# Four terms of one group's attention sum added by accumulating transfers

## What was changed

For group 1 alone, VectorE keeps the seven products (tap 0 into one sum, tap 1 into a second sum that lies in `raw`, taps 2 to 6 into the two halves of `term` in turn). GpSimd issues four accumulating transfers, which add taps 2 and 4 to the first sum and taps 3 and 5 to the second. VectorE adds tap 6 to the first sum. TensorE turns the two sums in place of three sources. Before a half of `term` is written again, VectorE waits for the transfer that reads it. The load of the next window waits for the seven products in place of the adding steps.

```diff
-        ATTENTION_1_BEFORE = {2: (0, 1), 3: (1, 4), 4: (4, 6), 5: (6, 11)}
+        ATTENTION_1_BEFORE = {2: (0, 1), 3: (1, 4), 4: (4, 5), 5: (5, 8)}
...
+        second_sum = raw[:, :, :].rearrange("p m n -> p (m n)")[:, 0:TG * D].rearrange("p (t d) -> p t d", t=TG)
+        TERMS_1 = (attn[:, :, :], second_sum, term[:, 0, :, :], term[:, 1, :, :],
+                   term[:, 0, :, :], term[:, 1, :, :], term[:, 0, :, :])
+
+        def attention_1(part):
+
+            for m in range(*part):
+                if m in (4, 5):
+                    nc.vector.wait_ge(added[m % 2], 16)
+                if m == 6:
+                    nc.vector.wait_ge(added[0], 32)
+                if m < K:
+                    attention_mul(nc.vector, 1, m, TERMS_1[m], TG, 0, TG).then_inc(term_1_done, 1)
+                else:
+                    nc.vector.wait_ge(term_1_done, K)
+                    nc.vector.tensor_tensor(attn[:, :, :], attn[:, :, :], term[:, 0, :, :],
+                                            ALU.add).then_inc(attn_1_summed, 1)
+
+        def add_terms_1(eng):
+
+            sums = (attn[:, :, :], second_sum)
+            for k in range(2, K - 1):
+                eng.wait_ge(term_1_done, k + 1)
+                if k >= 4:
+                    eng.wait_ge(added[k % 2], 16)
+                eng.dma_start(sums[k % 2].rearrange("p t d -> p (t d)"), TERMS_1[k].rearrange("p t d -> p (t d)"),
+                              accum_op=ALU.add).then_inc(added[k % 2], 16)
...
-            sp.wait_ge(attn_step, STEPS_1)
+            sp.wait_ge(term_1_done, K)
...
             pool.wait_ge(zeroed, 2)
+            add_terms_1(pool)
...
-                        attention(1, TG, (a, b))
+                        attention_1((a, b))
...
-                sources = (term[:, 1, :, :], attn[:, :, :], term[:, 0, :, :])
-                for m, src in enumerate(sources):
-                    pe.wait_ge(attn_step, STEPS_1 - 2 + m)
+                for m, src in enumerate((second_sum, attn[:, :, :])):
+                    if m == 0:
+                        pe.wait_ge(added[1], 32)
+                    else:
+                        pe.wait_ge(attn_1_summed, 1)
...
-                            begin, end = m + part + t == 0, m == 2 and part == 1 and t == TG - 1
+                            begin, end = m + part + t == 0, m == 1 and part == 1 and t == TG - 1
```

More of the change, by code:

```diff
@@ L198, in build @@
         attn_ready = sem("attn_ready")
+        term_1_done = sem("term_1_done")
+        added = [sem(f"added{a}") for a in range(2)]
+        attn_1_summed = sem("attn_1_summed")
         sum_step = sem("sum_step")
@@ L342, in build @@
         STEPS = 2 * K - 2
-        STEPS_1 = STEPS - 1
         SHUFFLES = 16 * 24
@@ L347, in attention @@
         def attention(g, row0, part=(0, 2 * K - 1)):
-            before = (g - 1) * STEPS - (0 if isinstance(g, int) and g == 1 else STEPS - STEPS_1)
+            before = (g - 2) * STEPS
             total = attn[:, :, :]
```

## What the kernel has to compute

```python
w = softmax(weight_gen, axis=-1)                  # (2, 4096, 8 heads, 7 taps)
x_unf = x_pad[:, arange(S)[:, None] + arange(7)]  # six tokens of padding in front
x = einsum('bshk,bskhg->bshg', w, x_unf).reshape(8192, 192)
h = x @ moe_w_in                                  # 192 -> 2048
x = (relu(h) ** 2) @ moe_w_out                    # 2048 -> 192
h = x @ moe2_w_in
out = (h * sigmoid(1.702 * h)) @ moe2_w_out
```

## Baseline

| what | value |
|---|---|
| median of three runs | 1124.14 us |
| profiled execution, its time | 1124.35 us |
| its span in the trace | 1122.6 us |
| TensorE matmuls, busy | 1117.2 us (100%) |
| VectorE, busy | 720.3 us (64%) |
| ScalarE, busy | 675.5 us (60%) |
| GpSimd, busy | 2.9 us (0%) |
| chain that ended last, share of TensorE | 98% |
| DMA engines' busy share, 30 to 40 us | 0.76 |
| the same, 40 to 50 us | 0.15 |

### Its profile

How to read it: one execution, slowest core, us unless ns; L and a number is a source line. 1 busy time by engine, 2 the same in 40 slices (tenths; PEclk the granted TensorE clock), 3 DMA queues, 4 the chain that set the end, 5 groups by cost and what they waited for, 6 DMA issues and landing times.

```text
span 1122.6 us, 25698 instructions
## 1 busy us (share of the span) xinstructions
PE 1117.2 (100%) x9995; PEld 931.2 (83%) x9995; DVE 720.3 (64%) x879; ACT 675.5 (60%) x747; POOL 2.9 (0%) x9
## 2 busy tenths in 40 slices
PE   8999999999999999999999999999999999999999
PEld 7988888888888888888888888888888888888888
DVE  7885684846758467584665947658475684845433
ACT  8865655656565555665556565565664656656574
POOL 1000000000000000000000000000000000000000
PEclk9999999999999999999999999999999999999999
DMA  6410101010010100101001010010101101000001
GB/s 201 150 64 20 42 8 45 14 49 14 6 43 14 49 14 9 43 12 49 14 11 43 9 49 14 13 44 7 48 14 26 35 6 46 14 14 15 1 5 27
DMA packets 79233, 36.49 MB, mean 33 GB/s; under 512 B 58156, under 2 KB 75948, under 8 KB 79080
## 3 DMA queue, kind: packets, MB, share of 16 engines
q1 hardware_dynamic: 78458, 35.45, 11.7%
q10 hardware_dynamic: 750, 0.70, 0.2%
HBM read 24.30 MB, written 6.29 MB: 27 GB/s over the span
## 4 chain that ended last, share of the span: by engine, by line
PE 98%; DVE 1%; ACT 0%; DMA 0%; issue 0%; DVEq 0%; ACTq 0%; SPq 0%
PE hidden L1038 40%; PE acc L1049 20%; PE acc L1057 20%; PE acc L1053 10%; PE hidden L1042 5%; PE acc L1124 1%; PE hidden L1113 1%; PE acc L971 0%; DMA probs<-weight_gen 0%; PE acc L1199 0%; DVE gate L331 0%; PE acc L1168 0%; PE hidden L1117 0%; DVE term L331 0%; ACT win L304 0%
## 5 line engine op out<-in xcount | busy, mean ns | idle before, releaser
L1038 PE MATMUL hidden<-xin,win 64*128 64x512 f32 x3968 | 683.2, 386 | 0.4 <-DVE wout L320 0.4
L1049 PE MATMUL acc<-g_hi,wout 64*128 64x512 f32 x1984 | 528.9, 386 | 0.0
L1038 PEld LDWEIGHTS hidden<-xin,win 64*128 64x128 f32 x3968 | 462.4, 184 | 77.5 <-DVE wout L320 0.8
L748 DVE TENSOR_TENSOR g_lo<-gate,g_hi 128x1024 fp32r<-128x1024 f32 x255 | 312.3, 1225 | 231.6 <-ACT g_hi L569 226.5
L1049 PEld LDWEIGHTS acc<-g_hi,wout 64*128 64x128 f32 x1984 | 365.0, 184 | 38.6
L1053 PE MATMUL acc<-g_lo,wout 64*128 64x512 f32 x992 | 304.2, 386 | 0.0
L1057 PE MATMUL acc<-g_lo,wout 64*128 64x512 f32 x992 | 304.2, 386 | 0.0
L1057 PE MATMUL acc<-g_hi,wout 64*128 64x512 f32 x992 | 303.9, 386 | 0.0
L552 ACT ACTIVATE first<-hidden 128x1024 f32<-128x1024 f32 x128 | 131.4, 1027 | 199.8 <-PE hidden L1038 199.7
L565 ACT ACTIVATE gate<-hidden 128x1024 f32<-128x1024 f32 x128 | 131.2, 1025 | 187.1 <-PE hidden L1038 174.8
L1053 PEld LDWEIGHTS acc<-g_lo,wout 64*128 64x128 f32 x992 | 182.5, 184 | 19.6 <-DVE g_lo L748 0.3
(11 more groups left out here) (115 smaller groups left out, 433.6 us busy)
## 6 DMA issues: line engine op xcount, KB each, us to landing
window<-x SPq DMA_DIRECT2D x14, 960.0 KB, 4.7
out<-work SPq DMA_DIRECT2D x360, 16.0 KB, 1.4
raw<-term SPq DMA_DIRECT2D x336, 16.0 KB, 1.8
work<-moe_w_out SPq DMA_DIRECT2D x8, 384.0 KB, 3.8
probs<-weight_gen SPq DMA_DIRECT2D x1, 1568.0 KB, 8.6
work<-moe_w_in SPq DMA_DIRECT2D x3, 512.0 KB, 4.6
work<-moe_w_in SPq DMA_DIRECT2D x5, 256.0 KB, 4.7
work<-moe_w_in SPq DMA_DIRECT2D x7, 128.0 KB, 3.9
```

The lines of the kernel that those rows point to most:

```text
L748: nc.vector.tensor_tensor(g_lo[:, s.k, :], gate[:, s.k, :], g_hi[:, s.k, :], ALU.subtract).then_inc(g_ready, 1)
L1038: return nc.tensor.matmul(hidden[:, s.k, chunk, :], w[rows, wi, odd if place else even], xt[rows, xi, :], start=start, stop=stop)
L1049: return nc.tensor.matmul(acc[b.acc][:, 0, :], wo[rows, 2 * b.j + c, wcols], g_hi[rows, b.k, c * N:(c + 1) * N], start=start, stop=False)
```

## A guess before measuring

TensorE's chain, 98% of the span, was taken to set the time. Two landings L, less slack and the 0.65 us gained, gave 2L - 6.85 us; L about 5.3 us made +3.8 us, 1128.0 us, range 1123.6 to 1135.0 us.

## On the chip

The edit cost 0.84% of the run time.

The changed kernel takes 1133.97 us (median of six runs, 1132.86 to 1134.60) against 1124.26 us: 1.0084 times as long, 95% interval 1.0072 to 1.0096, 9.7 us slower. Its profiled execution took 1133.99 us, with a span of 1132.2 us.

A forecast was written before the change was run, and what follows sets the result against it.

The forecast's parts named there:

- Slower, with a range up to 1135.0 us: Whole kernel: slower than before, chance 0.68; within 0.2% 0.30, faster by over 0.2% 0.02; range 1123.6 to 1135.0 us.
- the longest landing that the prediction priced, 6.3 us: Plain loads of 384 KB while the queues were full; with this landing the change was to cost 5.8 us.
- The gain of one source, 0.65 us: TensorE's turn: one of three sources dropped, sixteen transposes taking 0.71 us, about 0.65 us net of overlap.
- What VectorE no longer does is only room for waits: VectorE: four additions of some 0.95 us leave, one sum still added; 2.85 us net, off the end's chain.
- One landing of 5.3 us, used twice: Time L for each of two transfers in a row, estimated between plain loads' 3.8 and 6.3 us.
- the path that the prediction followed: From tap 2's product at 30.77 us: landing, product 0.95, subtraction 1.21, product 0.95, landing; TensorE starts at about 33.9 + 2L.

## Afterwards

### Why the prediction was right in its direction and short in its size

The forecast was 3.8 us slower, 1128.0 us; measured were 9.7 us, 1133.97 us. The main cause is shown: TensorE's turn of group 1 (the transposes of its sums) starts 7.8 us late because two accumulating transfers in a row, those of taps 3 and 5, take 10.9 and 3.8 us to land, and TensorE waits for the second. With the transfers and their waits left out the kernel took 1124.35 us, the time of before. The long first landing has two parts, of which neither alone explains it: a queue full of loads, and adding at half the rate of copying. With a 1568 KB load moved from ahead of the transfers to behind them the kernel took 1130.91 us, with copies in place of additions 1128.52, with both 1125.36.

- **Slower, with a range up to 1135.0 us: right.** TensorE was full, the change could give back one turned source, and it added waits that TensorE sees; as forecast, the turn waits for tap 5's addition. The range held 1133.97 us by its width and not by its terms: with the longest landing that the prediction priced, 6.3 us, its sum comes to 1130.1 us.
- **The gain of one source, 0.65 us: right in the trace, too small to be seen in the time.** With the transfers left out the pair of weight blocks behind the turn and pair 7, pair 8, started 0.70 us earlier than before the change, while the median moved by 0.1 us, within its uncertainty.
- **What VectorE no longer does is only room for waits: right.** The three additions net (2.85 us) were not enough: VectorE waited 8.0 us for landings.
- **One landing of 5.3 us, used twice, was mis-sized, and its sum came near by luck.** It was guessed between plain transfers of the same size. On the path that the prediction followed, tap 2's took 7.6 us behind the loads and tap 5's 3.8 us once they had passed: 11.4 us together against 10.6, as the second error (1.5 us down) cancels most of the first (2.3 us up). The prediction named the full queues and the second operand, but put its guess below a contended load's 6.3 us. Two additions under way at half rate (205 to 212 GB/s alone, where a copy moved 415), in a backlog of loads that held 98.5% of the engines' time from 31 to 35 us, go past it: 7.6 us for tap 2 and 10.9 for tap 3.
- **The chain ran through tap 3, not tap 2.** The prediction followed tap 2's landing, tap 4's product and a subtraction for TensorE. After that subtraction VectorE still waited 1.88 us for tap 3's landing: its addition goes out behind tap 2's, and tap 5 needs its half of `term`. With the 1568 KB load later, leaving out tap 2's addition brought tap 3's landing from 7.4 to 4.4 us.
- **The way to the issue was no term of the sum.** From the end of tap 2's product to its transfer's issue it was 0.57 us (30.66 to 31.23), at tap 5's 0.29 us (43.77 to 44.06).
- **The clock was no term of the sum.** After TensorE stood still for 3.1 us the granted clock fell from 1.00 to 0.50, the lower of its two levels, and from the turn to pair 8 it took 7.75 us. With matmuls of ones in the waits the clock stayed at 1.00 and the same work took 5.68 us; the kernel took 1131.73 us, 2.2 us less.

By the trace the 9.6 us of span are: 7.8 us of later turn, less 0.5 us for the source that is not turned (6.22 us from the turn to pair 8 before, 5.68 with the clock up), plus 2.1 us of clock, plus 0.3 us behind pair 8. The forecast had the turn 4.4 us late; the other 3.4 us are 0.8 of the two landings, 1.9 of tap 3's and 0.9 of issue, less 0.1 for work done a little sooner.

TensorE's first wait, 3.1 us at pair 6, ahead of the turn, is not to be added to the later turn: with both waits filled the turn began at 47.93 us, as the landing had it. The clock's fall followed it, before the second wait began (0.56 from 42 to 44 us); no run fills one wait alone. Two waits in a row on one engine are not to be added when the second ends with something that did not depend on the first.

The Trainium skill, page "DMA: Bandwidth & Descriptors", section "Anatomy of one DMA — SWDGE (gpsimd) path", gives a transfer issued by GpSimd 2.0 us plus its bytes at 436 GB/s, which for 384 KB is an estimate of 2.9 us. The copies after the loads come near it (3.1 and 2.5 us); the additions do not (4.5 and 3.8 us).

From 33 to 35 us the loads' queue had 97.8% of the engines' time and GpSimd's 5.5% (414 packets against 7), with its first two transfers issued at 31.23 and 31.92 us; with the 1568 KB load later its queue had begun to move them by then, 0.39 MB in the same 2 us. The same page of the Trainium skill, section "Queues, rings and completion order", says that an engine serves its queues by turns, packet by packet; in that stretch the trace shows no such sharing, and no run here shows why.

### What to carry to other kernels

Price a transfer put on a path by the landing that it will have in its own stretch: look at how full the queues are when it is issued, how many of its kind are under way together, and whether it adds or copies. Count the time from the operand to the issue as well. A chain with two landings in a row needs each its own number, and the branch with the later one decides. When TensorE is to wait for some microseconds, add the work behind the wait at the lower clock to the price.

### What was not expected of the hardware

- An accumulating transfer of 384 KB inside the on-chip memory moved 205 to 212 GB/s alone, a copy of the same bytes 415 GB/s; issued after the loads had passed, they landed in 4.5 and 3.8 us against 3.1 and 2.5 us.
- Transfers issued by GpSimd at 31.23 and 31.92 us, behind a backlog of loads, moved 0.02 MB up to 35 us, and 0.63 MB in the 4 us after, when the loads' queue was at 28.8%. With the 1568 KB load moved away, too, GpSimd's queue moved only 0.02 MB in the first 1.6 us after an issue.
- With the load later and copies, TensorE waited 1.3 and 0.2 us and the granted clock stayed at 1.00; with the load later and tap 2's addition left out it waited 2.5 us, and the clock was 0.50 from 44 to 46 us. With copies alone, too, it waited 2.5 us, and the clock was 0.50 from 42 to 44 us.
